# Reordering the opening of a fused attention and mixture kernel: w1 before w2, and all weights from one queue

## The edit

The opening ends with unit 3, and TensorE's first six chunks (tiles 0 and 1 by w1's blocks 0 to 2) come during unit 4, ahead of w2's turns, which all stand in unit 5. SyncE issues w1's blocks 0 to 2 between the attention loads, then w2 in halves of 768 KB, then w1's blocks 3 to 7, of which 4 to 7 wait for turns of w2. w2's raw data and its turned form get other places. The output rows of units 2 to 7 are sent from ScalarE's queue. The turns I no longer follow their chunk by one: up to two after a chunk, in the order of tiles, and a turn whose chunk's PSUM bank has been given away takes a bank of its own; a class `Order` works out counts, slots and banks from the steps. The clamp of group 3's gate moves from GpSimd to VectorE. Cut to its core:

```diff
 OPENING = (
-    "G0 L0 G1 L1 C0 D0 B1.0 A1.0 B1.1 A1.1 k1.0 T0 P0 S0 q1.0 T1 P1 Z1.1 S1 N3 G2 Y0 V0 T2 P2 T3 L2 G3 S2 S3 P3 "
-    "Y1 E0 L3 Y2 Y3 C2 D2 F0 B3.0 B3.1 X0 T4 A3.0 S4 P4 A3.1 Z3.0 Z3.1 t0 Y4 T5 t1 p0 G4 S5 P5 Q0 t2 v0 p1 "
-    "L4 K4 t3 v1 p2 M4"
+    "G0 L0 G1 L1 C0 D0 B1.0 A1.0 B1.1 A1.1 k1.0 T0 P0 S0 q1.0 T1 P1 Z1.1 S1 N0 Y0 V0 T2 P2 T3 G2 L2 w0 S2 S3 P3 "
+    "Y1 E0 C2 Y2 Y3 F0 D2 Q0 w1"
 )
-LAG = 6
+LAG = 4
 FILL = {
-    6: ("t4 v2 p3", "t5 v3 p4 w0", "t6 v4 p5", "", ""),
-    7: ("t7 v5 p6 w1", "v6 p7 w2", "v7", "1", "1"),
-    8: ("2", "2", "2", "", "2"),
-    9: ("2", "2", "2", "1", "1"),
+    4: ("", "", "1 w2 1 G3 L3 2 C3 2", "", ""),
+    5: ("t0 t1 p0 t2 v0 p1", "t3 v1 p2", "t4 v2 p3 w3", "t5 v3 p4 t6 v4 p5 w4", "t7 v5 p6 w5 v6 p7 v7"),
+    6: ("1 w6", "1", "1 w7 1", "", "1"),
+    7: ("1", "1", "2", "1", "1"),
+    8: ("1", "1", "2", "", "1"),
+    9: ("1", "1", "1", "", "1"),
 }
...
+FIRST = [(i, c) for c in range(3) for i in range(2)]
+def chunk_order():
+    order = list(FIRST)
+    for i in range(TILES):
+        order += [(i, c) for c in range(CHUNKS) if (i, c) not in FIRST]
+    return [CHUNKS * i + c for i, c in order]
...
+    def chunk():
+        h = begun[0]
+        n = order[h]
+        for kk in range(3):
+            steps.append(("H", n, kk))
+            if (h, kk) in planned:
+                steps.append(planned[h, kk])
+        done.add(n)
+        if h >= len(FIRST):
+            for _ in range(2):
+                if turn_order[turned[0]] in done and turn_order[turned[0]] != n:
+                    turn_one()
+                    if turned[0] - added[0] >= 3:
+                        add_two()
...
+            if kind == "I":
+                self.i[n] = len(self.i) + 1
+                place = uses.index(("H", n))
+                self.own_bank[n] = place < len(uses) - 3
...
-    w2_raw = [at(f"w2_raw{e}", [P, FT, DM], F32, r_w + (3 + e) * V_PART) for e in range(E)]
-    w2T = [at(f"w2T{i}", [P, KT, FC], F32, r_w + (3 + E) * V_PART + i * W_PART) for i in range(2)]
+    w2_raw = [at(f"w2_raw{e}", [P, FT, DM], F32, r_w + (4 + e) * V_PART) for e in range(E)]
+    w2T = [at(f"w2T{i}", [P, KT, FC], F32, a) for i, a in enumerate((r_ht + (RING - 3) * FC * 4, r_ft))]
...
         def sent_by_act(u):
-            return 1 if u in (2, 3) else 0
+            return len(row_pieces(u % PER_HALF)) if 2 <= u < 2 * PER_HALF else 0
...
             def load_w2(e):
-                sp.dma_start(w2_raw[e][:], w2_dram[e]).then_inc(w2_in[e], 16)
+                for h in range(PARTS):
+                    rows = slice(FJ * h, FJ * (h + 1))
+                    sp.dma_start(w2_raw[e][:, rows, :], w2_dram[e, :, rows, :]).then_inc(w2_in[e], 16)
             def load_w(c):
                 e, h = divmod(c, PARTS)
-                if 3 <= c < 3 + E:
-                    sp.wait_ge(w2T_filled, KT * PARTS * (c - 2))
-                if c == 3 + E:
-                    sp.wait_ge(phi_filled, CHUNKS)
+                if c >= E:
+                    sp.wait_ge(w2T_filled, KT * PARTS * (c - E + 1))
...
             load_k_of(sp, 2, 0, BT)
-            load_w2(0)
+            load_w(0)
+            load_w(1)
             def load_beside(u):
                 if u == 0:
                     sp.wait_ge(qd_done, 2)
                     load_q(2)
+                    load_w(2)
+                    flag_read[0] = read_flag(0)
+                    sp.dma_start(dp[:], probs.rearrange("(i p) e -> p i e", p=P)).then_inc(small_in, 16)
+                if u == 1:
                     load_v(2)
-                    flag_read[0] = read_flag(0)
+                    next_gates(3)
+                    load_w2(0)
+                    sp.dma_start(phi_sb[:], phi.rearrange("(k p) s -> p k s", p=P)).then_inc(phi_in, 16)
+                if u == 2:
                     load_w2(1)
-                if u == 2:
+            def load_late(u):
+                if u == 3:
                     load_w2(2)
-                if u == 3:
                     load_w2(3)
-                    load_w(0)
-                if u == 4:
-                    load_w(1)
-                    load_w(2)
-                if u == 5:
-                    load_w(3)
-                    load_w(4)
-                if u == 6:
-                    load_w(5)
-                    load_w(6)
-                    load_w(7)
+                    for c in range(E - 1, CHUNKS):
+                        load_w(c)
```

More of the change, by code:

```diff
@@ L53, in token @@
     return (w[0], int(number), int(f) if f else None)
-def chunk_steps(n):
-    steps = []
[L59 to L78, removed]
@@ L81, in first_stage, with split_x @@
[L81 to L91, removed]
+FIRST = [(i, c) for c in range(3) for i in range(2)]
[4 more added lines that the diff above has]
+    return [CHUNKS * i + c for i, c in order]
+def first_stage():
+    order = chunk_order()
+    turn_order = list(range(TILES * CHUNKS))
+    steps = []
+    halves, split, begun, turned, added = [1], [0], [0], [0], [0]
+    done = set()
+    planned = {}
+    def split_x():
+        while split[0] < TILES and split[0] // 3 < halves[0]:
+            old = split[0] - X_RING
+            if old >= 0 and any(CHUNKS * old + c not in done for c in range(CHUNKS)):
+                return
@@ L92, in split_x, with turn_one, add_two @@
             steps.append(("x", split[0], None))
             split[0] += 1
-    def chunks(count):
[L97 to L101, removed]
+    def turn_one():
+        n = turn_order[turned[0]]
+        steps.append(("I", n, None))
+        turned[0] += 1
+    def add_two():
+        for _ in range(2):
+            n = turn_order[added[0]]
+            steps.append(("J", n, None))
+            added[0] += 1
+            if n % CHUNKS == CHUNKS - 1:
+                at, i = begun[0], n // CHUNKS
+                chain = (("a", i, None), ("b", i, None), ("c", i, None), ("d", i, 0), ("d", i, 1))
+                spots = ((1, 0), (1, 1), (2, 0), (2, 1), (3, 1)) if i == 0 else ((1, 1), (2, 0), (3, 0), (4, 0), (5, 0))
+                for one, (later, kk) in zip(chain, spots):
+                    planned[at + later, kk] = one
@@ new lines, in chunk @@
+    def chunk():
[7 more added lines that the diff above has]
+        if h >= len(FIRST):
+            for _ in range(2):
+                if turn_order[turned[0]] in done and turn_order[turned[0]] != n:
+                    turn_one()
+                    if turned[0] - added[0] >= 3:
+                        add_two()
+        late = h - (TILES * CHUNKS - 22)
+        if late in (0, 4, 8):
+            steps.append(("m", late // 4, None))
+        if n % CHUNKS == CHUNKS - 1:
+            split_x()
+        begun[0] += 1
@@ L103, in fill @@
+    def chunks(count):
+        for _ in range(count):
+            if begun[0] < TILES * CHUNKS:
+                chunk()
     def fill(what):
@@ L109, in fill @@
                 steps.append(token(w))
[L111 to L115, removed]
+    steps.extend(token(w) for w in OPENING.split())
     for u in range(LAG, UNITS):
@@ L128, in first_stage @@
         if u % PER_HALF == 0:
-            steps.extend((kind, u // PER_HALF - 1, None) for kind in "EF")
+            if u > LAG:
+                steps.extend((kind, u // PER_HALF - 1, None) for kind in "EF")
             halves[0] = u // PER_HALF
-            split_x(begun[0] // CHUNKS)
+            split_x()
         if u % 2 and m + 2 < UNITS // 2:
             steps.append(("L", m + 2, None))
-        if m + 1 < UNITS // 2:
+        if LAG < u and m + 1 < UNITS // 2:
             steps.append(("D" if u % 2 else "C", m + 1, None))
@@ L147, in first_stage @@
     halves[0] = HALVES
[L148 to L152, removed]
-    return steps
+    split_x()
+    chunks(TILES * CHUNKS)
+    while turned[0] < TILES * CHUNKS:
+        turn_one()
+        if turned[0] - added[0] >= 3:
+            add_two()
+    while added[0] < TILES * CHUNKS:
+        add_two()
@@ new lines, in first_stage, with __init__, take_bank @@
+    for at in sorted(planned):
+        if at[0] >= TILES * CHUNKS:
+            steps.append(planned[at])
+    return steps
+class Order:
+    def __init__(self, steps):
+        self.h, self.i, self.acc = {}, {}, {}
+        self.slot, self.slot_after = {}, {}
+        self.bank, self.bank_after = {}, {}
+        self.own_bank = {}
+        self.tile_first, self.tile_last, self.chunk_first = {}, {}, {}
+        free = [(0, k) for k in range(RING)]
+        uses = []
+        turned = [n for kind, n, _ in steps if kind == "I"]
+        for at, (kind, n, f) in enumerate(steps):
+            if kind == "t" and f is None and n == CHUNKS - 1:
+                uses += [("t", k) for k in range(3)]
+            if kind == "H" and f == 0:
+                self.take_bank(uses, ("H", n))
+            if kind == "H" and f == 2:
+                self.h[n] = len(self.h) + 1
+                i, c = divmod(n, CHUNKS)
+                self.tile_first.setdefault(i, n)
```

(126 more changed lines are left out.)

15 lines of the change are left out of this document (3 added, 12 removed).

## The program it belongs to

```python
# 1. gated linear attention: batch 4, heads 8, seq 768, head_dim 48
f = 1.0 / (1.0 + np.exp(-f_logit))
for t in range(S):
    state = f[:, :, t, :, None] * state + np.einsum('bhd,bhe->bhde', k[:, :, t], v[:, :, t])
    y[:, :, t] = np.einsum('bhd,bhde->bhe', q[:, :, t], state)
x = y.transpose(0, 2, 1, 3).reshape(3072, 384)
# 2. four experts, w1 (4, 384, 1024), w2 (4, 1024, 384)
p = domain_probs / (domain_probs.sum(-1, keepdims=True) + 1e-09)
for e in range(E):
    h = np.maximum(x @ w1[e], 0.0)
    out += p[:, e:e + 1] * (h @ w2[e])
# 3. soft mixture, 8 experts with 4 slots each, phi (384, 32)
logits = out @ phi
d = softmax of logits over the rows;  c = softmax of logits over the slots
slot_input = d.T @ out
result = c @ (the 8 experts' two products on slot_input)
```

## Where the time went without the edit

| | |
|---|---|
| time, median of 3 runs | 896.42 us (895.33 to 896.55) |
| profiled execution's own time | 895.36 us |
| its span | 893.6 us |
| mean granted TensorE clock | 0.968 |
| TensorE (PE) busy | 832.3 us, 93% |
| VectorE (DVE) busy | 370.8 us, 41% |
| ScalarE (ACT) busy | 261.5 us, 29% |
| GpSimd (POOL) busy | 88.1 us, 10% |
| chain that ended last | PE 85%, SyncE's queue 6%, DMA 3%, DVE 2% |

### Profiler output for the unedited kernel

One profiled execution on the slowest core, in us unless ns is written; L12 is line 12 of the kernel. 1 busy time (PEld: TensorE's weight loads), 2 busy tenths in 40 slices (PEclk: granted clock), 3 DMA queues, 4 the chain that ended last, 5 costly groups with the idle time before them and its releaser, 6 DMA issues.

```text
span 893.6 us, 17304 instructions
## 1 busy us (share of the span) xinstructions
PE 832.3 (93%) x7079; PEld 613.8 (69%) x7079; DVE 370.8 (41%) x793; ACT 261.5 (29%) x539; POOL 88.1 (10%) x91
## 2 busy tenths in 40 slices
PE   7675999999999999999999999999999999999863
PEld 5564777777787777778777777777777777775422
DVE  5252544444444444444544454444433334333203
ACT  4253642322332333232323222322222212221003
POOL 2112741001010101010101010100000000001000
PEclk9788899999999999999999999999999999999798
DMA  9975500203002300320030203020006000039896
GB/s 156 295 202 132 160 15 1 55 20 62 1 22 54 61 1 8 60 56 13 8 60 17 52 2 68 8 48 1 14 8 219 1 1 1 1 113 410 296 381 215
DMA packets 135591, 73.65 MB, mean 82 GB/s; under 512 B 106832, under 2 KB 129360, under 8 KB 135504
## 3 DMA queue, kind: packets, MB, share of 16 engines
q1 hardware_dynamic: 132208, 71.73, 28.4%
q10 hardware_dynamic: 3296, 0.74, 0.4%
HBM read 63.01 MB, written 4.72 MB: 76 GB/s over the span
## 4 chain that ended last, share of the span: by engine, by line
PE 85%; SPq 6%; DMA 3%; DVE 2%; issue 1%; ACT 1%; DVEq 0%; ACTq 0%
PE ph L1683 12%; PE ph L1685 10%; PE ph L1684 10%; PE ph L1692 6%; PE po L1704 6%; PE po L1683 6%; PE po L1725 5%; PE po L1685 5%; PE po L1684 5%; PE po L1692 3%; PE pair L1599 3%; PE pc L1627 2%; DMA v<-in_moe_w_dram 2%; PE pc L1633 2%; SPq L745 2%; PE pair L1581 1%
## 5 line engine op out<-in xcount | busy, mean ns | idle before, releaser
L1052 ACT ACTIVATE fT<-ph 128x512 f32<-128x512 f32 x128 | 76.5, 597 | 326.4 <-PE ph L1692 326.4
L1683 PE MATMUL ph<-w_hi,x_hi 128*128 128x512 f32 x384 | 168.2, 438 | 0.0
L1685 PE MATMUL ph<-w_lo,x_hi 128*128 128x512 f32 x384 | 151.4, 394 | 0.0
L1684 PE MATMUL ph<-w_hi,x_lo 128*128 128x512 f32 x384 | 150.9, 393 | 0.0
L1332 DVE TENSOR_SCALAR h_tok<-ph,pn 128x512 f32<-128x512 f32 x128 | 96.0, 750 | 87.0 <-PE ph L1685 86.2
L1683 PEld LDWEIGHTS ph<-w_hi,x_hi 128*128 128x128 f32 x384 | 72.4, 189 | 47.1 <-issue 36.9
L1683 PE MATMUL po<-w_hi,x_hi 128*128 128x512 f32 x192 | 84.4, 440 | 0.0
L1685 PEld LDWEIGHTS ph<-w_lo,x_hi 128*128 128x128 f32 x384 | 72.3, 188 | 16.7
L1332 DVE TENSOR_SCALAR h_tok<-po,pn 128x512 f32<-128x512 f32 x64 | 48.0, 751 | 80.9 <-PE po L1685 80.9
L1684 PEld LDWEIGHTS ph<-w_hi,x_lo 128*128 128x128 f32 x384 | 72.9, 190 | 8.6
L1052 ACT ACTIVATE fT<-po 128x512 f32<-128x512 f32 x64 | 38.2, 597 | 133.8 <-PE po L1692 133.8
(11 more groups left out here) (278 smaller groups left out, 1057.0 us busy)
## 6 DMA issues: line engine op xcount, KB each, us to landing
v<-in_moe_w_dram SPq DMA_DIRECT2D x16, 1536.0 KB, 11.2
w_raw<-in_moe_w_dram SPq DMA_DIRECT2D x4, 1536.0 KB, 9.4
w_raw<-in_moe_w_dram SPq DMA_DIRECT2D x8, 768.0 KB, 6.9
w<-in_moe_w_dram SPq DMA_DIRECT2D x4, 1536.0 KB, 9.5
q_in<-in_q_dram SPq DMA_DIRECT2D x48, 96.0 KB, 2.7
v_in<-in_v_dram SPq DMA_DIRECT2D x48, 96.0 KB, 2.6
k_in<-in_k_dram SPq DMA_DIRECT2D x47, 96.0 KB, 2.6
f_in<-in_f_logit_dram SPq DMA_DIRECT2D x43, 96.0 KB, 2.6
```

The lines of the kernel that those rows point to most:

```text
L1052: a.activation(fT[n % F_RING][:].rearrange("p j t -> p (j t)"), h_bank[n % 3][:], ACT.Copy).then_inc(f_taken, 1)
L1683: t.matmul(bank, xh, w_hi[c][:, kk, :], start=(kk == 0), stop=False)
L1684: t.matmul(bank, xl, w_hi[c][:, kk, :], start=False, stop=False)
L1685: mm = t.matmul(bank, xh, w_lo[c][:, kk, :], start=False, stop=(kk == KT - 1))
```

## Expected

TensorE's idle or slow time before about 108 us was taken as the bound. Of 25.3 us of waits, 12 stay (8 and 4), so 13 come back: 896.4 - 13 = 883 us, 873 to 893 in 8 of 10 cases.

## On the chip

Change in run time: -1.6%.

The changed kernel takes 881.91 us (878.37 to 884.45, 4 runs) against 896.04 us (895.33 to 896.55, 4 runs): a ratio of 0.9838, with a 95% interval from 0.9813 to 0.9863. The profiled execution is one of the longer ones, 884.19 us with a span of 882.5, 11.1 us less than the span before.

The account below looks back on a forecast made before the run.

Parts of the forecast that it names:

- The bound: TensorE hardly pauses from about 108 us on, so its standing still or running slowly before that counts: 21.5 us idle in three stretches.
- the steadier clock: TensorE's granted clock, 0.60, 0.95 and 0.62 in three early stretches, may become steadier and add one us of gain.
- a wait of 11.3 us falling to 8: TensorE's 11.3 us wait for unit 4's turned keys goes; a hole of some 8 us stays before the first product.
- 14.0 of waiting: TensorE's waits for evictions of w2T, behind which stand the loads of w2 and, later, the rows and w1: 14.0 us.
- late blocks of w1: Loads of w4 to w7 wait for w2's turns, then are split on ScalarE and GpSimd: 4 us kept for them.
- the six products: Six products of nine matmuls, 3.7 us each, 22 us together, run while the last two w2 matrices land.
- It puts work that needs only x and the first 2.3 MB of w1 where TensorE waited for w2: In the opening, six products totalling 22 us go where TensorE waited for w2, though they can't fill all of it.
- The wait for unit 4's keys: TensorE waits 11.3 us for unit 4's turned keys, whose query load stood behind weight pieces in the one queue.
- some 8 us: Hole left on TensorE before the first product, because tile 0 of x needs the output rows of units 0 to 3.

## Afterwards

### Why the prediction was right, and where its steps were not

The forecast was 883 us, with 873 to 893 around it; 881.9 us was measured. The bound was right: TensorE sets the time, its work did not change (832.3 and 831.7 us busy), and the gain is idle time taken out of the first 108 us: 33.8 us before, 20.9 after. Of these 12.9 us 2.3 are lost again between 108 and 300 us, so that the whole profiled execution has 10.5 us less idle time, against 13 forecast. The busy sum fell by 0.6 us, so the steadier clock, put at about one, gave no more than that.

The size came out partly by luck. Up to 48 us the forecast had 3.3 us coming back, a wait of 11.3 us falling to 8; 2.2 came, but the waits grew to 13.4 us while the start, which stood in the sum at nothing, did 4.1 us more work. From 48 to 108 us it had 10 us coming back, 14.0 of waiting less 4 for late blocks of w1; 10.7 came, but not through the six products to which the forecast gave them.

**The main cause.** From 48 to 108 us TensorE stood still for 16.2 us before and 5.5 after, and its mean granted clock there rose from 0.85 to 0.98; that is 10.7 us, where the two profiled spans differ by 11.1. What fills this stage is the turning of w2, which took from 49.5 to 90.0 us before and takes from 61.1 to 82.7 after. Before, the copies of turned w2 stood in VectorE's list among scalings of keys and queries whose loads stood behind weights in SyncE's queue: the keys of group 4 alone held VectorE for 10.0 us and TensorE for 10.2. After, group 3's loads are issued ahead of the last two matrices of w2, all turns run in one block, and group 4's scaling comes behind it; VectorE still waits 3.4 us for those keys, at 96 to 99.5 us, but TensorE has products with w1 to do meanwhile, and no wait of more than 2.3 us is left on it from 60 to 130 us. The traces show the waits; that the place of the loads behind weights costs time was tried in the old order, where issuing them ahead of two blocks of w1 cut VectorE's wait from 10.0 to 6.1 us and the time from 894.5 to 889.7 us.

**The step that failed: "It puts work that needs only x and the first 2.3 MB of w1 where TensorE waited for w2".** The six products were to fill the wait, and their place is worth little or nothing: with them moved behind w2's turns the kernel took 882.1 us (3 us more by ratios, within the intervals), and the turns simply ran ten microseconds earlier, from 50.8 to 73.3 us. No wait of TensorE is put down to w2's loads in the traces before and after. The six were mis-sized as well: 3.7 us each came from adding means of matmuls that overlap, while in the trace they start 0.23 us apart at a granted clock of 1.00 and 0.43 at 0.50 (2.4 and 1.2 GHz). Nine take 2.1 us at the higher level, and the six together, the first product at the lower one and 1.3 us of other work between them, lasted 15.5 us, from 44.8 to 60.3, and not 22.

**The wait for unit 4's keys** was put down to a query load behind weights. The timeline before shows the keys' copy behind the low part of x, which waited for the rows of x. And it did not shrink: 11.3 us became 13.4 in three waits (scaled keys 4.3, unit 4's turned keys 3.8, low part of x 5.3), where a hole of "some 8 us" was forecast. Some 3 to 5 us of it are a cost that the change brings itself: the splits that give w1's low parts (w_lo) now run on GpSimd at the time of the shares and of x's split on VectorE, which took 3.42 and 3.41 us beside them. With the split of w1's block 1 moved behind x's, they took 0.26 and 0.55 us, and the kernel 876.5 us, 5.4 less by medians and 3 by ratios. Part of the wait for the scaled keys comes from ScalarE, which sends the rows ahead of the exponentials for these keys: with the rows sent by SyncE the wait was 2.5 us and not 4.3.

The Trainium skill, "SBUF — State Buffer", in its section "Who interferes with whom", says that VectorE with two SBUF inputs and a GpSimd instruction that reads SBUF exclude each other for a whole instruction, by order of issue. The trace agrees: the two held instructions began 0.1 and 0.4 us after the w_lo beside them (3.43 and 3.42 us long) and ended 0.1 and 0.4 us after it.

**The late blocks of w1**, 4 us in the sum, cost one wait of 2.3 us for a low part of w1, at 103 to 105 us. The 2.3 us of idle time between 108 and 300 us, where the kernel before had none, are waits for copies of other data and not for w1.

**The parts.** The quicker start, 4.1 us more work in the first 24 us, comes from ScalarE no longer waiting 4.45 us for group 2's gate. Given to the kernel before alone, by moving that gate, it was worth nothing: 893.6 us beside 894.0, with unit 4's keys waited for 13.0 us instead of 11.3. In the changed kernel its worth was not tried, for putting the gate back there left the start as quick (21.45 of 24 us busy against 21.96) and the time at 881.2 us. Sending the rows by ScalarE's queue is needed in the new order, where three blocks of w1 and half of w2 are issued by SyncE between 16 and 37 us: without it the last row piece goes out 8 us later and the kernel took 886.9 us. Given to the old order together with the attention loads ahead of two blocks of w1, it added nothing to the 5 us of the latter (889.7 us without it, 891.6 with it). All three in the old order gave 891.3 us: up to 108 us TensorE idled for 28.2 us, 15.5 of them from 48 us on, while every kernel with w2's turns in one block shows 4.6 to 5.6 us there.

**What stays open:** by elimination, 9 us by medians and 11 by ratios come with what the change does beyond these three parts, above all the new order of the w2 stage, where TensorE idles for 5.5 us and with the three parts in the old order for 15.5. How they divide between the block of turns, the attention loads of group 3 ahead of the last of w2, and w1 ahead of w2 was not tried: the places of w2 in SBUF and the waits of w1's loads hang together with the order, and no run took the old order of loads with the turns in one block. The later turns of the chunks' results and the clamp on VectorE were not tried alone either.

### What to carry to other kernels

When an engine waits for a copy on another, read that engine's own list ahead of the copy: here a copy of 0.7 us stood behind a load that it did not need, and that load stood behind weights in its queue. The order with the turns as one block and the steps that wait for loads behind it, beside independent products, left a third of the idle time that the interleaved one did (5.5 us against 16.2). A wait put down to data that are late can also be an engine held by another: here short instructions of VectorE stood still beside a long one of GpSimd, and moving that one gained 3 to 5 us. Size a run of pipelined matmuls by the distance of their starts in a timeline and not by the mean of a group.

### What the runs showed of the hardware that was not expected

- A long instruction of GpSimd held up short ones of VectorE: an elementwise product of 96 values a partition took 3.42 us beside a split of w1 on GpSimd (3.43 us) and 0.26 us without one.
- As far as these runs show, how fast rows of 24 to 72 KB landed went by what else was in flight and not by the engine that issued them. In the changed kernel ScalarE's landed 2.2 to 3.0 us (medians by size) behind their issue at 26 to 30 us, when the DMA engines moved 124 GB/s. With SyncE sending them, those that it issued at 28 and 29 us took 2.2 and 2.4 us, and those at 35 to 38 us, at 334 GB/s beside halves of w2, 5.3 to 8.0. In the old order with ScalarE sending them at 31 to 35 us, beside w2, its pieces of 72 KB took 6.7 us (median) and SyncE's 7.2. What ScalarE's queue gained in the changed kernel is the earlier issue, ahead of w2.

The Trainium skill, "DMA: Bandwidth & Descriptors", section "Issuing engines are not separate DMA queues", says that issuing from several engines saves only issue time. The traces agree: the landing times by engine are alike at like traffic (6.7 and 7.2 us), and the 8 us between the issues at 29.6 and 37.6 us are SyncE's other issues and waits ahead of the rows.
